# A retention and mixture-of-experts kernel: decay tables made on the chip from powers in three bfloat16 parts, and a chunk's scores and increment moved ahead of block one

**Profile.** The page is one execution under the profiler, slowest core; times in us unless marked ns, Lnnn a source line. Parts: engine busy times, 40 slices in busy tenths (PEclk is TensorE's granted clock), DMA queues, the critical chain, the costliest instruction groups (busy, mean ns, idle before and its releaser), DMA issues.

```text
span 945.4 us, 18806 instructions
## 1 busy us (share of the span) xinstructions
PE 930.6 (98%) x7604; PEld 752.8 (80%) x7604; DVE 518.7 (55%) x1180; ACT 295.0 (31%) x552; POOL 235.9 (25%) x216
## 2 busy tenths in 40 slices
PE   7999999999999999999999999999999999999997
PEld 5677777777777777777777777778998998999996
DVE  4675656665665466477766766771534344434420
ACT  2453444344443453010101010101443443534421
POOL 4213312322322000000011111001434643643611
PEclk9999999999999999999999999999999999999999
DMA  9995666666665578667675757285636546545500
GB/s 324 297 348 201 226 241 229 232 231 237 227 241 192 195 248 292 256 203 228 202 231 190 248 190 225 90 252 159 212 111 201 165 137 188 186 127 177 179 34 33
DMA packets 81413, 193.54 MB, mean 205 GB/s; under 512 B 8880, under 2 KB 17456, under 8 KB 81328
## 3 DMA queue, kind: packets, MB, share of 16 engines
q1 hardware_dynamic: 77488, 179.76, 56.0%
q0 software_dynamic: 3840, 12.59, 4.1%
HBM read 129.14 MB, written 63.18 MB: 203 GB/s over the span
## 4 chain that ended last, share of the span: by engine, by line
PE 96%; DVE 2%; DMA 1%; issue 1%; SPq 0%; POOLq 0%; POOL 0%; ACT 0%; DVEq 0%
PE bank L1018 28%; PE bank L1125 28%; PE bank L1166 14%; PE bank L1181 14%; PE bank L967 3%; PE bank L877 1%; PE bank L865 1%; PE bank L836 1%; PE bank L1146 1%; PE bank L901 1%; PE bank L1051 1%; DMA att_decay<-in_decays 1%; PE bank L1076 1%; PE bank L841 0%; PE bank L937 0%
## 5 line engine op out<-in xcount | busy, mean ns | idle before, releaser
L1018 PE MATMUL bank<-x,wi_hi 128*128 128x512 f32 x768 | 241.0, 395 | 2.0 <-DVE x L1239 2.0
L1018 PEld LDWEIGHTS bank<-x,wi_hi 128*128 128x128 f32 x768 | 141.7, 188 | 47.5 <-issue 10.9
L672 POOL TENSOR_TENSOR w_lo<-w_raw,w_hi 128x512 fp32r<-128x512 f32 x72 | 96.1, 1344 | 291.1 <-ACT w_hi L782 290.8
L1018 PE MATMUL bank<-x,wi_lo 128*128 128x512 f32 x384 | 149.7, 390 | 0.0
L1125 PE MATMUL bank<-wo_b,g_back 128*128 128x512 f32 x552 | 137.8, 400 | 0.0
L1245 DVE SCALAR_TENSOR_TENSOR u_sb<-u_sb,cst 128x512 f32<-128x512 f32 x96 | 77.0, 802 | 101.8 <-ACT u_sb L714 101.8
L782 ACT ACTIVATE w_hi<-w_raw 128x512 fp32r<-128x512 f32 x128 | 76.4, 635 | 166.9 <-DMA w_raw<-in_w 166.6
L714 ACT ACTIVATE u_sb<-bank 128x512 f32<-128x512 f32 x96 | 57.4, 598 | 187.4 <-PE bank L1018 187.4
L1125 PEld LDWEIGHTS bank<-wo_b,g_back 128*128 128x128 f32 x552 | 99.5, 189 | 18.5 <-issue 0.8
L1535 DVE TENSOR_TENSOR w_lo<-w_raw,w_hi 128x512 fp32r<-128x512 f32 x56 | 59.7, 1066 | 69.6 <-ACT w_hi L782 69.5
L1530 DVE SCALAR_TENSOR_TENSOR e_lo<-bank,e_hi 128x384 fp32r<-128x384 f32 x64 | 35.4, 553 | 95.0 <-ACT e_hi L813 94.9
(11 more groups left out here) (195 smaller groups left out, 1204.5 us busy)
## 6 DMA issues: line engine op xcount, KB each, us to landing
g_rows<-g_sb SPq DMA_DIRECT2D x96, 512.0 KB, 3.0
g_back<-g_rows SPq DMA_DIRECT2D x80, 512.0 KB, 3.7
w_raw<-in_w SPq DMA_DIRECT2D x128, 256.0 KB, 3.7
x_rows<-x SPq DMA_DIRECT2D x25, 256.0 KB, 4.7
g_back<-g_rows SPq DMA_DIRECT2D x16, 384.0 KB, 4.7
kT<-in_k_turned SPq DMA_DIRECT2D x22, 256.0 KB, 3.5
qT<-in_q_turned SPq DMA_DIRECT2D x22, 256.0 KB, 3.7
vin<-in_v SPq DMA_DIRECT2D x22, 256.0 KB, 4.2
```

What stands on the lines that cost most here:

```text
L672: pool.tensor_tensor(low, w_raw[:, (p * E_PIECES + n) % RAW, :], high.bitcast(F32), ALU.subtract).then_inc(w1_lo_done, 1)
L1018: last = pe.matmul(up[i % 2][:, :], w[:, t, fs], x[:, half, t, :], start=(t == 0 and n_ == 0), stop=(t == DT - 1 and n_ == 2))
```

**Starting point.**

| | before |
|---|---|
| median of 3 runs | 946.11 us |
| the profiled execution | 947.43 us |
| its span in the trace | 945.4 us |
| PE busy | 930.6 us (98%) |
| PE weight loads busy | 752.8 us (80%) |
| DVE busy | 518.7 us (55%) |
| ACT busy | 295.0 us (31%) |
| POOL busy | 235.9 us (25%) |
| chain that ended last, by engine | PE 96%, DVE 2%, DMA 1%, issue 1% |
| start of the first matmul of block one | 25.61 us |

**Computes.**

```python
# 1. retention: batch 4, heads 8, seq 768, head_dim 64
gamma = 1.0 - 2.0 ** (-5.0 - np.arange(H))
for t in range(S):
    state = gamma * state + einsum('bhd,bhe->bhde', k[:, :, t], v[:, :, t])
    y[:, :, t] = scale * einsum('bhd,bhde->bhe', q[:, :, t], state)
x = y.transpose(0, 2, 1, 3).reshape(B * S, H * D)         # 3072 x 512
# 2. a wide layer, d_ff 2048
r = np.maximum(x @ w_in, 0.0)
x = (s * (r * r) + b) @ w_out
# 3. eight experts, d_ff 1024, each takes at most 384 tokens, in order of the logits
logits = x @ w_gate
for e in range(E):
    out[mask_e] = np.maximum(x[mask_e] @ w1[e], 0.0) @ w2[e]
```

**Change tried.** The two tables are no longer loaded. ScalarE's queue loads two arrays instead: `factors`, 32 partitions of 1920 bfloat16 (120 KB), and `causal`, the 0/1 mask (64 KB). Each factor is a power of gamma cut into three bfloat16 parts, and 32 rows hold eight pairs of parts for four heads, so that one bfloat16 matmul of 128x512 gives the products of a table at once; three such matmuls give the three tables in PSUM. VectorE multiplies two by the mask into `att_decay`, ScalarE copies the third into `q_decay`. Seven filler matmuls stand where nine stood. Chunk 4's scores (into other banks) and chunk 3's increment leave block one's second step for the place ahead of block one, and VectorE's third weight split goes behind the fourth chunk's low part. The constants are loaded before four weight pieces and chunk 5 instead of behind them, and the third and fourth quarters of the turned weights are issued one step later, so that they come behind chunks 6 and 7.

```diff
 
 W_OG_PART_AT = {2: 0, 6: 1, 10: 2, 13: 3}
 W_OG_AT = {3: 0, 8: 1, 11: 2, 14: 3}
-TURNED_AT = {2: 1, 4: 2, 8: 3}
+TURNED_AT = {2: 1, 5: 2, 9: 3}
...
-FIRST_IDLE, SECOND_IDLE = 9, 5
+FIRST_IDLE, MIDDLE_IDLE, SECOND_IDLE = 5, 2, 5
+
+
+PARTS = [(0, 0), (0, 1), (1, 0), (1, 1), (0, 2), (2, 0), (1, 2), (2, 1)]
+N_FACTORS = 2 * (P + PAIRS * P) + P + PAIRS * P
...
+        put = region(C + 76 * KB, 16 * KB)
+        upper, factor = put("upper", [P, P]), put("factor", [len(PARTS) * PAIRS, N_FACTORS], BF16)
...
+        table_ps = bank[5:8]
...
         def att_ps(n):
+            if n == CPB:
+                return bank[2], bank[5]
             return bank[6:8] if n < CPB and n % 2 else bank[3:5]
...
@@ -509,12 +519,10 @@
             sp.dma_start(cst[:, 0:N_EARLY], const[:, 0:N_EARLY]).then_inc(decays_in, 16)
             for name in ("kT", "qT"):
                 load(name, 0)
-            sp.dma_start(att_decay[:, :, :].rearrange("p a b -> p (a b)"), decays[:, 0:HEADS * P]).then_inc(att_decay_in, 16)
             for name in ("vin", "kin"):
                 load(name, 0)
             for name in ("kT", "qT"):
                 load(name, 1)
-            sp.dma_start(q_decay[:, :, :].rearrange("p a b -> p (a b)"), decays[:, HEADS * P:]).then_inc(q_decay_in, 16)
             for name in ("kin", "vin"):
                 load(name, 1)
             load_chunk(2)
@@ -530,10 +538,10 @@
             load_chunk(4)
             sp.dma_start(wg[:, :, :].rearrange("p t e -> p (t e)"), w_gate).then_inc(gate_in, 16)
             load_turned(0)
+            sp.dma_start(cst[:, N_EARLY:], const[:, N_EARLY:]).then_inc(const_in, 16)
             for i in range(STAGE, 2 * STAGE):
                 load_piece(i)
             load_chunk(5)
-            sp.dma_start(cst[:, N_EARLY:], const[:, N_EARLY:]).then_inc(const_in, 16)
...
                 if n == 1:
-                    pool.wait_ge(q_decay_in, 16)
+                    pool.wait_ge(q_decay_made, 1)
...
         @block.scalar
         def _(act):
+            act.dma_start(factor[:, :].bitcast(F32), factors).then_inc(factors_in, 16)
+            act.dma_start(upper[:, :], causal).then_inc(upper_in, 16)
...
+            act.wait_ge(table_done, 3)
+            act.activation(q_decay[:, :, :].rearrange("p a b -> p (a b)"), table_ps[2][:, :], ACT.Copy).then_inc(q_decay_made, 1)
...
+            def decay_tables():
+
+                pe.wait_ge(factors_in, 16)
+                for i in range(3):
+                    at = i * (P + PAIRS * P)
+                    pe.matmul(table_ps[i][:, :], factor[:, at:at + P], factor[:, at + P:at + P + PAIRS * P],
+                              start=True, stop=True).then_inc(table_done, 1)
+
             pe.wait_ge(consts_cast, 1)
             keep_busy(FIRST_IDLE, bank[2])
+            decay_tables()
+            keep_busy(MIDDLE_IDLE, bank[2])
             scores(0)
             keep_busy(SECOND_IDLE, bank[2])
             apply(0)
             increment(0)
             for n in range(1, CPB):
+                if n == 1:
+                    pe.wait_ge(q_decay_made, 1)
                 scores(n)
                 if n > 1:
                     apply(n - 1)
                 if n + 1 < CPB:
                     increment(n)
             apply(CPB - 1)
+            pe.wait_ge(x_lo_done, 2 * (CPB - 1))
+            scores(CPB)
+            increment(CPB - 1)
             for blk in range(N_BLK):
                 x = x_pair[blk % 2]
                 pe.wait_ge(x_lo_done, 2 * CPB * (blk + 1))
@@ -1019,9 +1047,7 @@
                                              start=(t == 0 and n_ == 0), stop=(t == DT - 1 and n_ == 2))
                     last.then_inc(up_done, 1)
                     if blk == 0 and f == FIRST_SCORE_AT:
-                        increment(CPB - 1)
                         increment(CPB)
-                        scores(CPB)
                     if f in ATT_AT[blk]:
                         if blk and f > LOGITS_AT:
                             pe.wait_ge(logit_copied, blk)
...
@@ -1190,7 +1216,12 @@
         def _(dve):
             dve.memset(ones16[:, :], 1.0).then_inc(consts_cast, 1)
             dve.memset(ones, 1.0).then_inc(ones_filled, 1)
-            dve.wait_ge(att_decay_in, 16)
+            dve.wait_ge(upper_in, 16)
+            for half in range(2):
+                dve.wait_ge(table_done, half + 1)
+                dve.tensor_tensor(att_decay[:, half * PAIRS:(half + 1) * PAIRS, :], by_pair(table_ps[half][:, :]),
+                                  upper[:, :].unsqueeze(1).to_broadcast([P, PAIRS, P]), ALU.mult).then_inc(att_decay_made, 1)
+            dve.wait_ge(att_decay_made, 2)
 
             def piece(i):
                 dve.wait_ge(piece_hi, i + 1)
@@ -1290,7 +1321,7 @@
                 x_low(n)
                 if n == CPB - 2:
                     piece(1)
-                    piece(2)
+            piece(2)
             piece(3)
...
-    ages = np.maximum(i[None, :] - i[:, None], 0)
-    order = [2 * h + half for half in range(2) for h in range(PAIRS)]
-    att_decay = gamma[order][None, :, None] ** ages[:, None, :] * (i[:, None] <= i[None, :])[:, None, :]
-    q_decay = own[:, :, None] ** (i + 1)[None, None, :]
-    decays = np.concatenate([att_decay.reshape(P, -1), q_decay.reshape(P, -1)], 1) / np.sqrt(HD)
+    causal = (i[:, None] <= i[None, :]).astype(np.float32)
+    onto = gamma[:, None] ** i[None, :] / np.sqrt(HD)
+    factors = np.zeros((len(PARTS), PAIRS, N_FACTORS), np.uint16)
+
+    def in_parts(x):
+        parts, rest = [], x.astype(np.float32)
+        for _ in range(3):
+            parts.append((rest.view(np.int32) & HIGH_BITS).view(np.float32))
+            rest = rest - parts[-1]
+        return [(x.view(np.uint32) >> 16).astype(np.uint16) for x in parts]
+
+    def place(at, left, right):
+        left, right = in_parts(left), in_parts(right)
+        for n, (l, r) in enumerate(PARTS):
+            factors[n, :, at:at + P] = left[l]
+            factors[n, :, at + P:at + P + PAIRS * P] = right[r]
+
+    for half in range(2):
+        own_head = np.zeros((PAIRS, PAIRS, P))
+        own_head[np.arange(PAIRS), np.arange(PAIRS)] = onto[half::2]
+        place(half * (P + PAIRS * P), gamma[half::2, None] ** -i[None, :].astype(np.float64), own_head.reshape(PAIRS, -1))
+    rows, powers = np.zeros((PAIRS, P)), np.zeros((PAIRS, PAIRS * P))
+    for half in range(2):
+        rows[half, half * HD:(half + 1) * HD] = 1.0
+        powers[half] = (onto[half::2] * gamma[half::2, None]).reshape(-1)
+    place(2 * (P + PAIRS * P), rows, powers)
```

More of the change, by code:

```diff
@@ L121, with program @@
 N_EARLY = 2 * (HEADS + PAIRS) + 2
-def program(nc, q_turned, k_turned, k, v, w_in, w_out, w_out_turned, w_gate, w1, w2, const, decays, digits,
+def program(nc, q_turned, k_turned, k, v, w_in, w_out, w_out_turned, w_gate, w1, w2, const, causal, factors, digits,
             out, x2_rows, g_rows):
@@ L300, in program @@
         const_in, gate_in, digits_in = sem("const_in"), sem("gate_in"), sem("digits_in")
-        att_decay_in, q_decay_in, decays_in = sem("att_decay_in"), sem("q_decay_in"), sem("decays_in")
+        decays_in, upper_in, factors_in = sem("decays_in"), sem("upper_in"), sem("factors_in")
+        table_done, att_decay_made, q_decay_made = sem("table_done"), sem("att_decay_made"), sem("q_decay_made")
         turned_in = [sem(f"turned_in{c}") for c in range(QUADS)]
@@ L1564, in constants @@
     ways = np.concatenate([np.arange(1, WAYS[k_] + 1) * UNIT[k_] + (LEAST if k_ < HIGH else 0.0) for k_ in range(PASSES)])
-    return c, decays.astype(np.float32), np.ascontiguousarray(np.broadcast_to(ways.astype(np.float32), (P, ways.size)))
+    return c, causal, factors.reshape(len(PARTS) * PAIRS, N_FACTORS).view(np.float32), np.ascontiguousarray(np.broadcast_to(ways.astype(np.float32), (P, ways.size)))
 def kernel(q, k, v, moe_w_in, moe_w_out, moe_s, moe_b, moe2_w_gate, moe2_w1, moe2_w2):
@@ L1573 @@
     nc = bacc.Bacc("TRN2", target_bir_lowering=False, num_devices=1)
-    table, decays, digits = constants(moe_s, moe_b)
+    table, causal, factors, digits = constants(moe_s, moe_b)
     def turned(x):
@@ L1594 @@
     arrays = {"q_turned": turned(q), "k_turned": turned(k), "k": by_token(k), "v": by_token(v), "w_in": exchanged(moe_w_in), "w_out": moe_w_out,
-              "w_out_turned": moe_w_out.T, "w_gate": padded(moe2_w_gate), "w1": moe2_w1, "w2": moe2_w2, "const": table, "decays": decays, "digits": digits}
+              "w_out_turned": moe_w_out.T, "w_gate": padded(moe2_w_gate), "w1": moe2_w1, "w2": moe2_w2, "const": table, "causal": causal, "factors": factors, "digits": digits}
     arrays = {f"in_{n}": np.ascontiguousarray(a) for n, a in arrays.items()}
```

**Predicted.** TensorE sets the end once block one begins; loads and the first chunks' chain bind the ramp. Tables 1.5 to 2, split 0.6 and stream 1.1 us sum to 3.2 to 3.7, less a little: 942.8 us, range 941.0 to 944.7.

**Outcome.** Run time stayed within half a per cent, down by 0.4%.

| | before | after |
|---|---|---|
| median, first comparison | 946.3 us (944.03 to 947.23, 6 runs) | 942.37 us (940.69 to 943.75, 6 runs) |
| ratio, 95% interval | | 0.996 [0.9944, 0.9975] |
| median, second comparison, same chip | 945.45 us (943.36 to 946.93, 19 runs) | 942.59 us (941.07 to 944.86, 10 runs) |
| ratio, 95% interval | | 0.997 [0.9959, 0.9981] |
| profiled execution | 947.43 us | 940.69 us |

The kernel is faster by 2.9 to 3.9 us, 0.3 to 0.4%. The two profiled executions lie 6.7 us apart, at opposite ends of what was timed, so what their traces show is more than the change brings; a second profile of each kernel stands further down.

The account below looks back on a forecast made before the run.

Parts of the forecast that it names:

- The first mask 2.5 us sooner: In the ramp: without the decay table's load, the first mask could start about 2.5 us sooner, right behind the first scores.
- 1.5 to 2 us for the tables: Loads ahead of block one: 584 KB less, 1.5 us at 386 GB/s, brings the first k sooner; counted 1.5 to 2 us.
- The table products and copies lie in time in which TensorE runs fillers: Early in the ramp: the three table products and the copies lie in filler matmul time.
- The split behind the low part, 0.6 us: End of the ramp: one of two weight splits goes behind the last chunk's low part, gaining about 0.6 us.
- The 1.1 us out of the stream: Increment and scores, 0.62 and 0.47 us, leave TensorE's steady stream for the wait before block one: 1.1 us, less what sticks out.
- The way to the other side: Before block one: chunk 4's loads land no sooner than its k did; start 26.1 us, kernel 946 to 946.6; slower given 0.04.
- The reordered loads were never waited for, so nothing was counted: Later loads: the reordered loads of the quarters were never waited for, so their new order counted for nothing.

Follow-up runs that it names:

- a second form with nine: Changed kernel with nine fillers ahead of table products, chunk 3's k loaded before weight pieces three and four, its increment before chunk 4's scores: 941.38 us, ratio 0.9958.

**Why the number was right and half of its terms were not.**

The forecast was 942.8 us and the kernel takes 942.4 to 942.6. The direction, and the two things that it rested on (fewer bytes ahead of block one, and work taken out of TensorE's steady stream into a wait), are confirmed. The main cause is that pair together: the tables made on the chip alone took 945.37 us and the moved scores, increment and split alone 945.15, both the time of the kernel before (945.3); with both, and the new load order, it took 942.59. With 768 KB of unread loads put back in the tables' places the changed kernel took 944.65 us, so that the gain hangs on the bytes. In the first profile of the changed kernel the moved scores wait 0.2 us for chunk 4's turned q, with the loads put back 0.63 us, and 1.43 us where they are moved and the tables are loaded. One limit to "neither alone": the tables alone were held back by a half clock, and with six fillers in the wait ahead of block one they took 944.18 us, 1.3 less than the kernel before beside them.

- **The first mask 2.5 us sooner, and 1.5 to 2 us for the tables.** The sum took the table's landing at 9.30 us as the usual case. A second profile of the kernel before has it by 6.89 us and block one at 23.33 instead of 25.61. Against 6.89 the changed kernel's first mask is not sooner but later, 7.88 and 8.35 us in its two profiles. In the first profile of before, TensorE waited 2.71 us for the mask and then had half its clock up to 15 us. Executions of before with a mean clock of 0.997 or less took 946.7 us, the others 944.6; 11 of 31 were of the former kind, and none of 16 of the changed kernel. If they all had such a stretch (the trace shows it in one), about 0.7 us (11/31 of 2.1) of the mean gain is half-clock time that the changed kernel never meets, and about 2 us is the rest. The forecast named neither.
- **The table products and copies lie in time in which TensorE runs fillers.** That failed. The change cut the unbroken filler from nine matmuls to five, and the first scores then took 2.08 us instead of 1.16, the fillers behind them 1.44 to 2.32 us instead of 1.25. With nine fillers ahead of the products the changed kernel took 940.85 us in four executions, 1.7 less; a second form with nine took 1.2 less. So what the tables cost was above all the slower start, and not the 1.46 us of their products.
- **The split behind the low part, 0.6 us.** Right in kind, too small in the trace: with it put back alone TensorE waited 1.60 us ahead of block one. The kernel took 943.59 us, 1.0 more, which the intervals do not tell apart. The two splits took 2.89 us there, where the row read before had 2.04; both fell on GpSimd's work on k here, and one of two there.
- **The 1.1 us out of the stream.** Right. From block one's first matmul to the first of the second weight's products it was 340.8 us before and 338.5 after in the first profiles, 1.1 of it the moved work and 1.1 the wait told next; in the second ones it was 340.0 with a wait of 0.52 us in it and 339.8 with a pause of 0.98.
- **The way to the other side,** block one at 26.1 us because chunk 4's loads come late. The mechanism was right, and it is what the moves without the saved bytes met. Its time of 946 to 946.6 us was not: the start moves by 0.45 us, but the same 1.1 us leave the stream, which by its own numbers gives 945.5; the moves alone took 945.15.
- **The reordered loads were never waited for, so nothing was counted.** The quarters themselves were not waited for, but what stood behind them was. In the kernel before, TensorE waited 1.08 us at 72.30 us for an increment whose k had landed late; the row calls it "issue", and the prediction had read no row behind 60 us. With the old order put back alone the wait is there again, 1.06 us, and the kernel took 943.11 us; with the new order it is absent in all seven profiles. Three of these have an unexplained pause of about 1 us near 58 us, so what the order is worth in time stays open.

So the mechanism was right and the number came out partly by luck. The sum started from 946.11 us, where the kernel before takes 945.3 in larger samples. It left out the half clock in four of ten executions and the late k (about 0.7 and 0.5 us), and it had the split too small; against these stand a tables' term too large and a slow start that cost 1.2 to 1.7 us. That the tables alone bring nothing measurable with nine fillers and with fillers ahead of block one (944.54 us) stays unexplained beyond one wait of 1.26 us for a gather in its profile.

**What to carry to other kernels.**

Take a load out of a saturated stream together with work that needs what comes behind it; either alone may show nothing. When filler matmuls are replaced by useful small ones ahead of a latency-bound start, look at the duration of the first real matmuls after them: nine fillers in one piece instead of five and two were worth 1.2 to 1.7 us here. And before a wait in one profile is priced, profile the same kernel a second time, and follow a wait labelled "issue" through the engine that feeds the instruction.

**What the runs showed of the hardware.**

With the tables made on the chip and nothing moved, a wait of 1.99 us ahead of a dense stream was followed by 3.4 us at 1.2 GHz in the trace, and seven of ten executions had a mean clock of 0.997; with six filler matmuls in that wait all ten had 0.998 or more (945.37 to 944.18 us). Waits of 2.00 and 2.01 us at the same place in two profiles of the kernel before were not followed by it.

VectorE's split of 128x512 took 0.67 to 0.69 us, and 1.44 to 1.53 us where GpSimd's multiplication of a 128x512 k lay over about 0.9 us or more of it, in the ramps of all 14 profiles. A VectorE term read from one row holds only for what GpSimd does beside it.

The granted clock in the trace did not show the slow start, which is read from durations alone. In the changed kernel's windows (length, busy PE, PEld, DVE, ACT, POOL, granted clock, DMA share, GB/s) it reads 1.00 while the scores take 2.08 us, and it reads 1.00 as well where they take 1.16:

```profile
5.00:7.00 2.00, 2.00 (x14) 1.31 (x14) 0.70 (x2) 0.43 (x1) 0.00 (x0) 1.00 1.01 340
```

That 2.08 us is the lower level is read from the kernel before: scores of 16 such matmuls took 2.08 us at 13.03 us, where the granted clock was 0.50. The first fillers took 0.43 us each (nine in 3.93), 512 columns at 1.2 GHz, and later ones 0.25. The Trainium skill, "TensorE: Matmul & The Clock Gate", section "What's actually happening", says of the clock that "the default state is throttled, and activity releases the throttle"; the durations agree. The same page, section "Seeing it yourself", warns that trace events of the clock have been unreliable; the row of 1.00 beside scores of 2.08 us agrees with that, and the duration decides.

The landing of one and the same load differs by microseconds between executions: the decay table at 9.30 us and by 6.89 us, with the same loads issued ahead of it. The trace doesn't show why.
